# Batch ends in a chunked linear recurrence: no state work in a batch's first chunk, no key-value work in its last

## What was changed

With `opens(n)` and `closes(n)` for a batch's first and last chunk, the program leaves out at build time: in a first chunk the matmuls of the queries with the state, the decay of the state, and the matmul that adds the carry (the state is then copied from the products and not added to); in a last chunk the turning back of the keys and its copies, the key-value products, the decay and the sum of the state, and the carry's copy. The table `goes_on` goes, and so do the memsets of state and carry at the start. `going_on(n)` and `turned_by(i)` recount what the semaphores wait for. The remaining lines of the diff put `turned_by(i)` in the place of `i * TA` in further waits.

```diff
+def opens(n):
+    return n % NC == 0
+def closes(n):
+    return n % NC == NC - 1
+def going_on(n):
+    return n - n // NC
+def turned_by(i):
+    return i * TA - 2 * (i // NJ)
...
# loads of the values (SyncE)
-                            sp.wait_ge(sm["kv_ready"], i * U + u + 1)
+                            sp.wait_ge(sm["y_ready"], i * U + u + 1)
+                            sp.wait_ge(sm["kv_ready"], going_on(max(i * U + u - 1, 0)) + CREDIT)
...
# GpSimd, start
-                    g.memset(carry[:, :, :], 0.0).then_inc(sm["carry_ready"], 1)
-                    g.memset(state[:, :, :], 0.0).then_inc(sm["state_ready"], 1)
...
# VectorE, phase
-                                if u == U - 1:
-                                    w.tensor_scalar(carry[:, :, :], thr[u][:, :, :], goes_on[:, bass.ds(np_ + u, 1)], None,
-                                                    ALU.mult).then_inc(sm["carry_ready"], 1)
+                                if u == U - 1 and not closes(np_ + u):
+                                    w.tensor_copy(carry[:, :, :], thr[u][:, :, :]).then_inc(sm["carry_ready"], 1)
...
# VectorE, output and state
+                                if opens(n0 + u) or closes(n0 + u):
+                                    continue
                                 dve.wait_ge(sm["y_ready"], n0 + u + 1 + CREDIT)
                                 dve.wait_ge(p_level[u], (i + 1) * LEVELS)
-                                dve.wait_ge(sm["state_ready"], n0 + u + 1 + ONE)
-                                w.scalar_tensor_tensor(out=state[:, :, :], in0=state[:, :, :], scalar=goes_on[0:D2, bass.ds(n0 + u, 1)],
-                                                       in1=pview(u, LEVELS)[:, :, None].to_broadcast([D2, H, D]),
-                                                       op0=ALU.mult, op1=ALU.mult).then_inc(sm["decayed_ready"], 1)
+                                dve.wait_ge(sm["state_ready"], going_on(n0 + u) + ONE)
+                                w.tensor_tensor(state[:, :, :], state[:, :, :], pview(u, LEVELS)[:, :, None].to_broadcast([D2, H, D]),
+                                                ALU.mult).then_inc(sm["decayed_ready"], 1)
                             elif step == "state":
                                 u = x
-                                dve.wait_ge(sm["decayed_ready"], n0 + u + 1)
-                                dve.wait_ge(sm["kv_ready"], n0 + u + 1 + CREDIT)
-                                w.scalar_tensor_tensor(out=state[:, :, :], in0=pG[u][0:D2, 0:HD].rearrange("p (h d) -> p h d", h=H),
-                                                       scalar=goes_on[0:D2, bass.ds(n0 + u, 1)], in1=state[:, :, :],
-                                                       op0=ALU.mult, op1=ALU.add).then_inc(sm["state_ready"], 1)
+                                if closes(n0 + u):
+                                    continue
+                                dve.wait_ge(sm["kv_ready"], going_on(n0 + u) + 1 + CREDIT)
+                                gained = pG[u][0:D2, 0:HD].rearrange("p (h d) -> p h d", h=H)
+                                if opens(n0 + u):
+                                    w.tensor_copy(state[:, :, :], gained).then_inc(sm["state_ready"], 1)
+                                else:
+                                    dve.wait_ge(sm["decayed_ready"], going_on(n0 + u + 1) - (n0 + u) // NC - 1)
+                                    w.tensor_tensor(state[:, :, :], gained, state[:, :, :], ALU.add).then_inc(sm["state_ready"], 1)
...
# ScalarE, copies of the turned keys
-                            elif step == "turn_back":
+                            elif step == "turn_back" and not closes(n0 + x):
                                 evacuate(i, x, range(TF + 2 * x, TF + 2 * x + 2))
...
# TensorE
-                                mm.matmul(pM[:, 0:HD], upto[:, :], th[u][:, :, :].rearrange("p h d -> p (h d)"), start=True, stop=False)
+                                ins = mm.matmul(pM[:, 0:HD], upto[:, :], th[u][:, :, :].rearrange("p h d -> p (h d)"), start=True, stop=opens(np_ + u))
+                                if opens(np_ + u):
+                                    ins.then_inc(sm["thp_ready"], 1)
+                                    continue
                                 mm.matmul(pM[:, 0:HD], last[:, :], before_it[:, :, :].rearrange("p h d -> p (h d)"),
                                           start=False, stop=True).then_inc(sm["thp_ready"], 1)
...
-                            elif step == "turn_back":
+                            elif step == "turn_back" and not closes(n0 + x):
...
-                                        mm.matmul(pM[at, h * D:(h + 1) * D], A[u][:, h, at], v_t[u][:, h, :], start=True, stop=False)
-                                    for j in range(NBLOCK):
+                                        ins = mm.matmul(pM[at, h * D:(h + 1) * D], A[u][:, h, at], v_t[u][:, h, :], start=True, stop=opens(n0 + u))
+                                    for j in range(0 if opens(n0 + u) else NBLOCK):
                                         at = slice(j * BLOCK, (j + 1) * BLOCK)
                                         ins = mm.matmul(pM[at, h * D:(h + 1) * D], QT[u][:, h, at], state[:, h, :], start=False, stop=True)
...
-                            elif step == "products":
+                            elif step == "products" and not closes(n0 + x):
```

More of the change, by code:

```diff
@@ L262, in build @@
             level_mask = second[:, w2_at + HD + BLOCK:w2_at + HD + BLOCK + LOW * ODD].rearrange("p (e t) -> p e t", e=LOW)
-            goes_on = sb(a, "goes_on", [P, NU])
             re_t, im_t, q_t, k_t, v_t = (pair(n, [P, H, D]) for n in ("re", "im", "qin", "kin", "vin"))
@@ L339, in build @@
             g_ready, a_copied, a_high = per_slot("g_ready"), per_slot("a_copied"), per_slot("a_high")
-            n_first = 9
+            n_first = 7
             n_consts = n_first + 1 + 2 * LOW
@@ L431, in _ @@
                     sp.wait_ge(sm["y_ready"], NU + CREDIT)
-                    sp.wait_ge(sm["kv_ready"], NU + CREDIT)
+                    sp.wait_ge(sm["kv_ready"], going_on(NU) + CREDIT)
                     load_weights(sp, slice(0, 1), 0)
@@ L451, in done @@
                         pool.wait_ge(consts, step)
-                    for t, val in ((ident, 0.0), (upto, 1.0), (last, 0.0), (halfpi, float(np.float32(np.pi / 2))), (goes_on, 1.0)):
+                    for t, val in ((ident, 0.0), (upto, 1.0), (last, 0.0), (halfpi, float(np.float32(np.pi / 2)))):
                         done(g.memset(t[:, :], val))
-                    done(g.memset(goes_on[:, NC - 1::NC], 0.0))
                     done(g.affine_select(out=ident[:, :], in_=ident[:, :], compare_op=ALU.not_equal, fill=1.0,
@@ L501, in body @@
                                 pool.wait_ge(qk_loaded[u], (i + 2) * 32)
-                                pool.wait_ge(sm["tp_ready"], i * TA + TA + turns_until(u))
+                                pool.wait_ge(sm["tp_ready"], turned_by(i) + TA + turns_until(u))
                                 g.tensor_tensor(qk[u][:, :, :], q_t[u][:, :, :], k_t[u][:, :, :], ALU.mult).then_inc(sm["qk_ready"], 1)
@@ L518, in body @@
                                 pool.wait_ge(sm["rmd_ready"], np_ + u + 1)
-                                pool.wait_ge(sm["tp_ready"], i * TA + TA + 2 * u + 2)
+                                pool.wait_ge(sm["tp_ready"], turned_by(i) + TA + 2 * u + 2)
                                 g.tensor_tensor(r_[u][:, :, :], rd[u][:, :, :], rmd[u][:, :, :], ALU.mult).then_inc(sm["r_ready"], 1)
@@ L597, in body @@
                                 dve.wait_ge(sm["qr_ready"], np_ + u + 1)
-                                dve.wait_ge(sm["tp_ready"], i * TA + TA + turns_until(u))
+                                dve.wait_ge(sm["tp_ready"], turned_by(i) + TA + turns_until(u))
                                 for dst, src in ((qcs, q_t), (kcs, k_t)):
@@ L618, in body @@
                                     dve.wait_ge(sm["absre_ready"], np_ + u + 1)
-                                    dve.wait_ge(sm["tp_ready"], i * TA + TA + 2 * u + 2)
+                                    dve.wait_ge(sm["tp_ready"], turned_by(i) + TA + 2 * u + 2)
                                     w.tensor_scalar(a1[u][:, :, :], mag[u][:, :, :], 1e-6, None, ALU.add).then_inc(sm["a1_ready"], 1)
@@ L655, in body @@
                                 dve.wait_ge(sm["thr_ready"], np_ + u + 1 + ONE)
-                                if u == U - 1:
-                                    w.tensor_scalar(carry[:, :, :], thr[u][:, :, :], goes_on[:, bass.ds(np_ + u, 1)], None,
-                                                    ALU.mult).then_inc(sm["carry_ready"], 1)
+                                if u == U - 1 and not closes(np_ + u):
+                                    w.tensor_copy(carry[:, :, :], thr[u][:, :, :]).then_inc(sm["carry_ready"], 1)
                             elif (stage, step) == ("lev", "first"):
```

(30 more changed lines are left out.)

## The program it belongs to

```python
B, H, S, D = 4, 8, 768, 48
mag = sqrt(a_re**2 + a_im**2)
scale = minimum(mag, 0.999) / (mag + 1e-6)       # the decay a is complex
for t in range(S):                               # S_re, S_im: [B, H, D, D], zero at t = 0
    S_re, S_im = ar*S_re - ai*S_im + outer(k[t], v[t]), ar*S_im + ai*S_re
    y[t] = q[t] @ S_re
x = y as [B*S, H*D] = [3072, 384]
x = gated layer (rms norm, w_gate and w_val to 1536, silu, w_out)
out = top-1 mixture of 8 experts (384 -> 1024 -> 384), scaled by the gate's softmax
```

## Where the time went without the edit

| | |
|---|---|
| time, median of 3 runs | 1227.9 us (1225.34 to 1230.34) |
| profiled execution: its time, its span | 1229.34 us, 1227.5 us |
| busy: PE, weight loads, DVE | 1143.3 us (93%), 992.2 us (81%), 817.3 us (67%) |
| busy: ACT, POOL | 632.3 us (52%), 350.1 us (29%) |
| matmul records | 19931 |
| mean granted TensorE clock | 0.978 |

### Profiler output for the unedited kernel

One profiled execution on the slowest core, in us unless ns is written; L12 is line 12 of the kernel. 1 busy time (PEld: TensorE's weight loads), 2 busy tenths in 40 slices (PEclk: granted clock), 3 DMA queues, 4 the chain that ended last, 5 costly groups with the idle time before them and its releaser, 6 DMA issues. The chain is left out here.

```text
span 1227.5 us, 46367 instructions
## 1 busy us (share of the span) xinstructions
PE 1143.3 (93%) x19931; PEld 992.2 (81%) x19931; DVE 817.3 (67%) x1631; ACT 632.3 (52%) x1396; POOL 350.1 (29%) x342
## 2 busy tenths in 40 slices
PE   1777899999999999999999999999998999999996
PEld 0446779788887969788797979788877999999996
DVE  5886967777877767777777777645266455545553
ACT  4757365564647465664647375553334334433342
POOL 7140333331506043332506042300002222222222
PEclk9979899999999999999999999999998999999999
DMA  6222321020303021020303020000306443343411
GB/s 167 67 66 42 105 47 35 22 61 3 80 3 79 4 47 36 23 60 3 80 3 80 3 48 9 16 15 3 117 16 217 166 136 95 111 145 132 138 39 32
DMA packets 157142, 78.35 MB, mean 64 GB/s; under 512 B 131020, under 2 KB 144876, under 8 KB 156961
## 3 DMA queue, kind: packets, MB, share of 16 engines
q1 hardware_dynamic: 148560, 59.04, 18.4%
q0 software_dynamic: 4384, 11.88, 3.3%
q10 hardware_dynamic: 4016, 4.73, 1.2%
HBM read 66.15 MB, written 11.06 MB: 63 GB/s over the span
## 5 line engine op out<-in xcount | busy, mean ns | idle before, releaser
L1155 PE MATMUL pO<-wo_sb,hid 128*128 128x384 f32 x576 | 207.8, 499 | 0.2 <-ACT x L949 0.2
L944 ACT ACTIVATE silu<-pGV 128x256 f32<-128x256 f32 x144 | 55.0, 384 | 209.4 <-PE pGV L1141 208.6
L1155 PEld LDWEIGHTS pO<-wo_sb,hid 128*128 128x128 f32 x576 | 103.6, 192 | 57.3 <-issue 2.6
L1489 ACT ACTIVATE h_hi<-pH 128x256 fp32r<-128x256 f32 x128 | 49.2, 384 | 164.9 <-PE pH L1434 164.9
L1139 PE MATMUL pGV<-xT_hi,wg_hi 128*128 128x256 f32 x432 | 133.5, 309 | 0.5 <-DVE hid L725 0.4
L725 DVE TENSOR_TENSOR hid<-silu,pGV 128x256 f32<-128x256 f32 x144 | 59.4, 415 | 101.8 <-ACT silu L944 101.4
L504 POOL TENSOR_TENSOR qcs<-qin,kin 128x384 f32<-128x384 f32 x24 | 24.5, 1021 | 354.1 <-issue 331.2
L1140 PE MATMUL pGV<-xT_lo,wg_hi 128*128 128x256 f32 x432 | 120.9, 280 | 0.3 <-issue 0.3
L1141 PE MATMUL pGV<-xT_hi,wg_lo 128*128 128x256 f32 x432 | 120.8, 280 | 0.0
L1140 PE MATMUL pGV<-xT_lo,wv_hi 128*128 128x256 f32 x432 | 120.8, 280 | 0.0
L1141 PE MATMUL pGV<-xT_hi,wv_lo 128*128 128x256 f32 x432 | 120.8, 280 | 0.0
(11 more groups left out here) (309 smaller groups left out, 3191.1 us busy)
## 6 DMA issues: line engine op xcount, KB each, us to landing
raw<-in_moe_w SPq DMA_DIRECT2D x20, 768.0 KB, 8.3
w_sb<-in_moe_w SPq DMA_DIRECT2D x16, 768.0 KB, 8.0
re<-in_a_re SPq DMA_DIRECT2D x24, 192.0 KB, 2.9
im<-in_a_im SPq DMA_DIRECT2D x24, 192.0 KB, 3.5
qin<-in_q SPq DMA_DIRECT2D x24, 192.0 KB, 2.8
kin<-in_k SPq DMA_DIRECT2D x24, 192.0 KB, 3.6
vin<-in_v SPq DMA_DIRECT2D x24, 192.0 KB, 3.7
routed_rows<-x ACTq DMA_DIRECT2D x24, 192.0 KB, 2.5
```

What stands on the lines that cost most here:

```text
L944: s.activation(act_g[f % 2], pGV[f % 2][:, 0:TOKS], ACT.Silu).then_inc(sm["act_ready"], 1)
L1155: ins = mm.matmul(pO[:, 0:HD], hid[:, f, s_ * P:(s_ + 1) * P], wo_sb[:, f, :], start=(f == 0), stop=(f == NF - 1))
L1489: s.activation(h_hi[:, f, :], pH[f % 3][:, 0:ROWS], ACT.Relu).then_inc(sm["h_hi_ready"], 1)
```

## Expected

The prediction took TensorE to bound the recurrence beside the gated layer; state products 2.8, key-value products 3.7, carry 1.4 to 2 and key turning 3.3 us made 11.2 to 11.8 us, giving 1217 us, 1212 to 1222 us in 8 of 10 cases.

## On the chip

The edit saved 1.2% of the run time.

The kernel after takes 1215.1 us (median of 9 runs, 1209.59 to 1219.59), the kernel before 1227.92 us beside it: 12.8 us less, ratio 0.9879 with a 95% interval of 0.9859 to 0.9899. The profiled execution took 1211.38 us with a span of 1209.3 us.

A forecast was written before the change was run, and what follows sets the result against it.

The forecast's parts named there:

- Whatever leaves TensorE's stream leaves the time, VectorE's and ScalarE's work is worth nothing.: Recurrence beside the gated layer: TensorE is the bound, busy 571.58 of 585 us; work taken from the other two gains nothing.
- The price is what a group takes in the stream, not the duration of its matmuls.: TensorE's stream: matmuls overlap, so a removed group is priced by what it takes in the stream.
- State products: First chunks, matmuls of queries with state: eight groups of 0.09 us, 0.7 us a chunk, 2.8 us for four.
- 11.2 to 11.8 us together, perhaps 1 us of it hidden.: Sum of the four removed TensorE groups; perhaps 1 us lost in the start, where TensorE still waits.
- The products: Last chunks, key-value products: 0.93 us a chunk, 3.7 us for four.
- The turning: Last chunks, turning back of keys: 19.8 us for 24 chunks, 0.83 us each, 3.3 us for four.
- The carry's matmul: First chunks, matmul adding the carry: 0.36 to about 0.5 us, four times, 1.4 to 2 us.
- It may spare one of the stalls for instructions.: TensorE's stream: 488 fewer matmuls and weight loads may spare one stall, of those making up much of 13 us idle; unsized.
- work term: TensorE's removed matmuls and key turning, summed to 11.2 to 11.8 us.
- stall term: Possible extra gain from a spared instruction stall on TensorE; named as what could add, given no size.
- The removed work was filler, and a wait opens in its place.: TensorE waiting for score block copies or a state: time stays about 1226 us; within 0.5% given chance 0.15.

## Review

### Why the prediction was right, and what it missed

The prediction gave 1217 us with a range of 1212 to 1222 us, and 1215.1 us was measured: 12.8 us less than before. Direction and size hold. The sum behind it was only in part the right one.

The main cause of the gain is that TensorE, which bounds the recurrence, has less to do, and beside that stalls less and runs at half clock for less time. In the stretch between the copies of the first and the last chunk's output it was busy 743.0 of 769.6 us before and 730.6 of 753.4 us after. With all of its removed matmuls put back, and VectorE's and ScalarE's work still out, the kernel took 1233.07 us, ratio 1.0039 to before: none of the gain was left.

- "Whatever leaves TensorE's stream leaves the time, VectorE's and ScalarE's work is worth nothing." Right. VectorE was 9.8 us and ScalarE 4.0 us less busy after the change, and the kernel with TensorE's work back shows that this alone buys nothing.
- "The price is what a group takes in the stream, not the duration of its matmuls." Right, and the point that decided the size. State products were priced at 0.7 us a chunk, where the busy time of their group, 39.5 us for 24 chunks, would say 1.65 us. Leaving them out in the 20 other chunks as well took 14.3 us of work off, 0.715 us each.
- "11.2 to 11.8 us together, perhaps 1 us of it hidden." A little too much. TensorE's work at full speed fell by 7.5 us in that stretch, and the spans ahead of it and behind it are 1.0 us shorter each, so 9.5 us at most. Two terms were mis-sized. The products had been read at a place where they took 0.93 us; elsewhere, without a stall, they mostly take 0.80 us. The turning had been taken from a group's busy time (0.83 us), against the prediction's own rule; in the stream it takes 0.66 to 0.76 us. The carry's matmul takes 0.36 us, not up to 0.5. By these, four batches come to 10.1 to 10.5 us.
- "It may spare one of the stalls for instructions." The right mechanism, but it had no number in the sum, and this is the weak step. Stalls with no releaser fell from 17.5 to 11.9 us in the stretch, and the time that TensorE was granted only 1.2 of 2.4 GHz, which the prediction did not name, from 17.1 to 7.2 us, worth 5.0 us. Of the 16.2 us that the profiled stretch got shorter, 7.5 are work, 5.0 clock and 3.7 idle time. The profiled pair differs by 18.2 us and the medians by 12.8, so in the median the clock and the idle time are worth less, some 3 us if the work is 9.5. That the total came out near the forecast is in part luck: a work term too high and a stall term left out, whose size hangs on the placement. With 32 small matmuls added at the start of both kernels the same change was worth 28.2 us, far outside the range, and with 64 it was 10.8 us.
- "The removed work was filler, and a wait opens in its place." It did not. TensorE's waits for other engines grew by 2.1 us (6.7 to 8.8 us).

Is the stall term a gift of the change or of the place that its instructions got? The place matters for the kernel before: 32 small matmuls in the idle start, no work otherwise, made it 1242.01 us where it took 1232.91 us beside them (ratio 1.0077), and over four placements, each 128 instructions further on, its stretch took 769.6, 778.1, 766.0 and 781.2 us at nearly equal work. Placements 256 instructions apart gave nearly the same, with stalls among the same rounds' products, and those 128 apart did not. The trace's queue for instructions moves 2.38 MB in 145 packets, 16.4 kB each on average, and the change took 976 of TensorE's instructions and 3 of 148 packets away. The Trainium skill has a unit that fits: "Runtime: NRT & Kernel Launch", section "Instruction fetch mechanics", says that an engine's instruction memory is refilled in blocks of 16 KiB, 256 instructions. That the stalls are such refills was not shown directly. The page also calls the cost of crossing a block mostly hidden; if the stalls are crossings, here it is not always, with single stalls of 1.5 to 2.6 us, nearly all inside bursts of short matmuls, and the measurement decides.

The kernel after, though, took 753.4, 754.5 and 755.0 us in three placements. Against the mean of the kernel before (773.7 us in four) its mean is 19.4 us shorter: 7.2 us of work, 6.5 us of clock, 5.7 us of idle time. Its stalls came to 11.9 to 13.2 us, those of the kernel before to 15.0 to 25.5 us. So the sign of the gain is no luck of one placement, and less stalling went with the change in every placement tried; the size is luck in part, 16.2, 23.6 and 11.0 us of the stretch at equal shifts. That shorter bursts are the reason for the fewer stalls is not shown. For it speak the last chunks, where no products follow the output any more and the kernel before had once stalled 1.98 us among them, and the kernel with the state products out everywhere, where the stalls fell on to 4.7 us. Against it speak two kernels. With the last chunks' matmuls alone put back it took 1236.2 us, more than with everything put back, and its new stalls lay mostly at untouched instructions. With everything put back, and so with bursts of the old length, the stalls were only 14.1 us, and the gain went by 8.8 us of work and 8.1 us of clock. Each of those edits also moved the stream, and burst and place were not separated there. All these splits come from one profiled execution per kernel.

The clock follows single stalls. Between 240 us and the end of the recurrence the eleven traces have 21 stretches at half clock. Each begins within 1.1 us of the end of one stall of 1.5 to 2.4 us, and each lasts 3.4 us, so it costs some 1.7 us more. Another 18 stalls of some 1.5 us or more there, the longest of the kernel after among them with 2.6 us, were followed by none, and what decides between the two was not found. The Trainium skill, "TensorE: Matmul & The Clock Gate", section "What's actually happening", says that a gate sets TensorE's clock by how busy it was recently; the traces agree, as far as every one of these drops has idle time of TensorE just ahead of it.

### What to carry to other kernels

Price a removed group on a saturated engine by the distance from its start to the next group's, at a place without a stall, and never by busy time per piece: for pipelined short matmuls the two differed by more than twofold (0.7 against 1.65 us). Where TensorE runs through long bursts of short matmuls, look also for idle time with no releaser and for stretches at half clock, and expect an edit to move both, by as much as its own work or more: 7.5 us of work and 8.7 us of the other two here. Before a difference of one per cent in such a program is put down to an edit, shift the stream of both kernels with a few instructions in an idle start (128 made the difference here) and time both again.

### What was not expected of the hardware

- The same program, 128 of TensorE's instructions further on in its stream, was 0.8% slower (1242.01 us, ratio 1.0077) with the same work (734.6 against 734.5 us in the stretch), 21.0 instead of 17.5 us of stalls and 28.1 instead of 17.1 us at half clock. The kernel after did not mind the same shift (ratios 0.9841 and 0.9879).
- 32 small matmuls at the start disappeared in a wait; 64 delayed the first chunk by 9.6 us and 96 by 22.5 us. The 32 added between 64 and 96 cost 12.9 us, 0.4 us each. In the trace each of them is two records, and 192 records take 41.1 us, 0.21 us each, far above the 0.02 us at which the short matmuls of the recurrence follow one another. Their weight loads are wider, 128x128 with a median of 333 ns against 128x32 with 110 ns, and fill the same 41.0 us; that the loads set the pace was not tested.
- One stall of about 2 us inside a busy stream can cost nearly twice its length: 21 of 39 such stalls were followed at once by 3.4 us at half clock.
